# GpSimd's weight sums and low parts are released by their data alone, not by VectorE's place in a slot

## What was changed

Two waits on `g_ready` are taken out of GpSimd's stream. The data waits (raw weights loaded, sums made, high parts made) stay, and so does the order of GpSimd's instructions.

```diff
@@ unit_sums(i, n)
             u = raw_units[n % 2]
             pool.wait_ge(unit_raw_loaded[n % 2], 64 * (2 * i + n // 2) + 64)
-            pool.wait_ge(g_ready, (i + 1) * SLOTS + 4 * n + 2)
             pool.tensor_tensor(out=u[:, 5, :], in0=u[:, 0, :], in1=u[:, 1, :], op=ALU.subtract).then_inc(t_made, 1)
@@ unit_los(i, n, part)
             first, last = ((0, FIRST_PART), (FIRST_PART, PRODUCTS))[part]
             pool.wait_ge(unit_hi, 2 * (i * PIECES + n) + part + 1)
-            pool.wait_ge(g_ready, (i + 1) * SLOTS + 4 * n + 4 + part)
             pool.tensor_tensor(out=unit_los_at[n % 2][:, first:last, :], in0=raw_units[n % 2][:, 1 + first:1 + last, :],
                                in1=f32(unit_his_at[:, 0:last - first, :]), op=ALU.subtract).then_inc(unit_lo, 1)
```

## The computation

```python
h = x @ w_in                       # 512 -> 2048
P = a[0] + a[1]*h + a[2]*h**2 + a[3]*h**3
Q = 1.0 + abs(b[0])*abs(h) + abs(b[1])*h**2
x = (P / (Q + 1e-6)) @ w_out       # 2048 -> 512
out = ((x @ w1) * (x @ w2)) @ w3 @ w_out2
```

## Baseline

| | |
|---|---|
| median of 3 runs | 1060.68 us |
| profiled execution, its own time | 1060.89 us |
| its span in the profile | 1059.1 us |
| TensorE matmul busy | 1043.5 us (99%) |
| VectorE busy | 794.3 us (75%) |
| ScalarE busy | 598.2 us (56%) |
| GpSimd busy | 196.8 us (19%) |
| GpSimd low parts of the units, waiting for VectorE's `nr` | 195.3 us, 32 times |
| GpSimd unit sums, waiting for VectorE's `nr` | 82.0 us, 16 times |

### One profiled run, no edit

The page is one execution under the profiler, slowest core; times in us unless marked ns, Lnnn a source line. Parts: engine busy times, 40 slices in busy tenths (PEclk is TensorE's granted clock), DMA queues, the critical chain, the costliest instruction groups (busy, mean ns, idle before and its releaser), DMA issues.

```text
span 1059.1 us, 16736 instructions
## 1 busy us (share of the span) xinstructions
PE 1043.5 (99%) x6148; PEld 863.0 (81%) x6148; DVE 794.3 (75%) x1169; ACT 598.2 (56%) x985; POOL 196.8 (19%) x196
## 2 busy tenths in 40 slices
PE   7999998999999999999999999999999999999998
PEld 6878877888888888888888888888888888888887
DVE  4159988989989988998998998986664655736660
ACT  4357777877877877877787787832123111411111
POOL 3603332221122121312321202200012001200000
PEclk9999999999999999999999999999999999999999
DMA  9979976111111411231141040154552346423412
GB/s 289 251 170 232 245 206 217 60 44 47 74 55 45 134 62 57 60 114 64 52 141 45 35 184 1 55 194 189 201 206 100 139 145 240 159 103 139 147 63 80
DMA packets 132270, 133.52 MB, mean 126 GB/s; under 512 B 91516, under 2 KB 111996, under 8 KB 126844
## 3 DMA queue, kind: packets, MB, share of 16 engines
q1 hardware_dynamic: 130492, 129.72, 37.8%
q10 hardware_dynamic: 1728, 3.15, 0.8%
HBM read 98.24 MB, written 34.60 MB: 125 GB/s over the span
## 4 chain that ended last, share of the span: by engine, by line
PE 96%; ACT 1%; issue 1%; DVE 1%; DMA 1%; ACTq 0%; SPq 0%; DVEq 0%
PE banks L1612 25%; PE banks L262 24%; PE banks L1672 22%; PE banks L1708 6%; PE banks L1690 6%; PE banks L772 4%; PE banks L791 3%; PE banks L832 2%; PE banks L819 2%; PE banks L810 2%; PE banks L761 1%; PE banks L803 1%; DMA w_raw<-in_moe_w 1%; ACT xt_sb L578 0%; ACT pT L562 0%
## 5 line engine op out<-in xcount | busy, mean ns | idle before, releaser
L262 PE MATMUL banks<-x_hi,weights 128*128 128x512 f32 x768 | 251.8, 390 | 0.0
L1612 PE MATMUL banks<-g_hi,weights 128*128 128x512 f32 x768 | 251.1, 389 | 0.0
L1672 PE MATMUL banks<-weights,ring 128*128 128x512 f32 x1008 | 232.2, 389 | 0.0
L1672 PEld LDWEIGHTS banks<-weights,ring 128*128 128x128 f32 x1008 | 189.3, 188 | 39.2
L1612 PEld LDWEIGHTS banks<-g_hi,weights 128*128 128x128 f32 x768 | 144.2, 188 | 30.0
L262 PEld LDWEIGHTS banks<-x_hi,weights 128*128 128x128 f32 x768 | 144.3, 188 | 29.8
L262 PE MATMUL banks<-x_lo,weights 128*128 128x512 f32 x384 | 149.5, 389 | 0.0
L1612 PE MATMUL banks<-g_lo,weights 128*128 128x512 f32 x384 | 149.5, 389 | 0.0
L1537 DVE TENSOR_TENSOR a<-a,banks 128x512 f32<-128x512 f32 x84 | 57.7, 687 | 63.2 <-PE banks L1672 62.4
L1460 DVE SCALAR_TENSOR_TENSOR sq<-sq,bcoef,habs 128x512 f32<-128x512 f32 x96 | 77.2, 804 | 36.0 <-ACT sq L1274 35.4
L1537 DVE TENSOR_TENSOR b<-b,banks 128x512 f32<-128x512 f32 x84 | 57.5, 685 | 61.8 <-PE banks L1672 61.8
(11 more groups left out here) (119 smaller groups left out, 1585.9 us busy)
## 6 DMA issues: line engine op xcount, KB each, us to landing
ring<-second_mlp_products_dram SPq DMA_DIRECT2D x24, 1792.0 KB, 7.2
v_sb<-in_v SPq DMA_DIRECT2D x44, 160.0 KB
qk_sb<-in_q SPq DMA_DIRECT2D x24, 256.0 KB, 3.7
x_transposed_dram<-y_sb SPq DMA_DIRECT2D x6, 1024.0 KB, 7.1
x_raw<-x_transposed_dram SPq DMA_DIRECT2D x5, 1024.0 KB, 6.4
w_raw<-in_moe_w SPq DMA_DIRECT2D x8, 512.0 KB, 5.3
raw_w<-in_moe_w_in SPq DMA_DIRECT2D x16, 256.0 KB, 3.3
raw_w<-in_moe_w_out SPq DMA_DIRECT2D x16, 256.0 KB, 3.2
```

Source lines behind the costliest of these rows:

```text
L262: last = nc.tensor.matmul(to[:, :], slot[:, m, a, cols], x[:, c, :], start=c == 0 and n == 0, stop=c == KC - 1 and n == 2)
L1612: last = nc.tensor.matmul(bank[4 + c][:, :], slot[:, m, a, cols], g[:, m % G_BUFS, :], start=m == 0 and n == 0, stop=m == SLOTS - 1 and n ...
L1672: last = nc.tensor.matmul(to[:, :], w[:, c, a, RING_OF[n], :], x[:, c, :], start=c == 0 and i == 0, stop=c == 1 and i == 2)
```

## On the chip

About level: a run takes 0.15% more time than it did.

The kernel with the change takes 1063.3 us (median of 20 runs), the kernel before 1061.57 us (20 runs): ratio 1.0015, 95% interval 1.0008 to 1.0021. It is slower by some 1.7 us, not by the 14 us that were forecast.

What follows compares the result with a forecast made beforehand. TensorE was taken to set the pace; low parts 37.2 us plus sums 7.4, less VectorE's spare 27.2 and g_lo's lead 2.6, leave 14.8 us of TensorE waiting for g_lo: 1075 us, range 1060 to 1086.

Steps and rivals of the forecast that it cites:

- nothing is earned by ending GpSimd's waits: On the path to the end: GpSimd's waits for VectorE bound nothing, so removing them saves no time.
- the collision and its place: A low part starts at 476.31 us, just ahead of VectorE's SBUF-only multiplication at 476.54, and holds VectorE there.
- each low part as a delay of its whole length: At VectorE's SBUF-only multiplication: VectorE held for about the whole subtraction, 32 low parts, 37.2 us.
- the sums as a cost of 7.4 us: After the low parts: four sums a piece follow at once, one 0.46 us collision for each of 16 pieces, 7.4 us.
- that spare time takes up the held time: In the four blocks of about 87 us: VectorE can absorb 7.8%, 27.2 us, of the delays.
- the forecast's own sum: Delay left as TensorE waiting for g_lo: 37.2 + 7.4 - 27.2 - 2.6 = 14.8 us.
- Its stated way to no slowdown: VectorE held for half of each subtraction, 22 us within the spare 27.2; time stays 1060.7 us; within 0.5%: chance 0.22.
- The 27.2 us: VectorE's spare time in four blocks: 7.8%, from TensorE busy 71.00 us and VectorE 65.46 in one stretch.
- The lead of `g_lo`: Ahead of the matmul that needs g_lo: 446.54 - 443.97 = 2.6 us, subtracted from the delay.

## Looking back

### Why the prediction was wrong: the direction held, the held time was nearly twice too large

The forecast was 1075 us, 1060 to 1086, by four terms: low parts (GpSimd's subtractions) that hold VectorE for their whole length, 37.2 us; GpSimd's sums, 7.4 us; less VectorE's spare time of 27.2 us in the four blocks; less a lead of 2.6 us of `g_lo` (the low part of `g`, made by VectorE) over TensorE. The kernel took 1063.3 us against 1061.57: slower, as forecast, but by 1.7 us (interval 0.8 to 2.2) and not by 14.

**The main cause of the outcome.** Once GpSimd's low parts wait only for their data, they start beside the middle one of VectorE's three multiplications in a slot (128 hidden units of a block of 512 tokens), and that operation's sum rises from 66.4 to 93.5 us. In all, VectorE is busy for 23.3 us more (817.6 against 794.3), and nearly all of that fits into the time in which it had waited: the idle time ahead of `sq`, the first of VectorE's seven operations of a slot, fell from 36.0 to 13.8 us. TensorE, busy throughout, notices it at one place in each of the four blocks. There ScalarE gets `g` 1.5 us later and copies the block's output banks 1.5 us later, and TensorE, which wants to write those banks, takes 2.91 to 3.05 us for twelve matmuls instead of 2.72. That is 1.09 us in all, and the stretch from TensorE's first to its last products with `g` grew by the same 1.09 us, from 515.43 to 516.52; that loss lies within the interval of 0.8 to 2.2 us for the whole kernel. With the wait kept only for the last of each block's four pieces of weights, just ahead of those copies, VectorE was still busy for 19.1 us more, TensorE's stretch was 515.44 us, and the kernel took 1061.22 us against 1061.86 of the kernel before, with no difference that could be measured. That shows the cause.

**Right: nothing is earned by ending GpSimd's waits.** The 195.3 and 82.0 us of waiting for VectorE went (low parts then waited 243.5 us for ScalarE), and no time came back.

**Right: the collision and its place.** The low part starts ahead of the multiplication that reads SBUF (the memory in which the kernel keeps its operands) alone. In the trace after, that operation takes 1.67 us instead of 0.69 when a 512-column low part, 1.40 us in GpSimd's record, runs beside it. The Trainium skill, in SBUF — State Buffer, section SBUF: two separate sides, says that VectorE (here with two SBUF inputs) and GpSimd share a port pair as an exclusive lock. The trace agrees on the operations: in the kernel before, the two on `poly`, with one input from a PSUM bank, keep their 0.68 and 0.75 us beside a low part of 1.30 us.

**Wrong: each low part as a delay of its whole length.** This is the step that failed, a term mis-sized. VectorE is held for 0.98 us by a low part of 1.40 and for 0.70 us by one of 1.23. Of the 1.40 us, from 477.48 to 478.88, the first 0.28 lie over the end of VectorE's operation before, whose record runs until 477.73, with its next due at 477.76; and the multiplication ends at 479.43, 0.55 us after GpSimd, where it takes 0.69 alone, so the last 0.14 us, by this reading of the records, held nothing. 0.28 + 0.98 + 0.14 = 1.40. Over 16 pieces this gives 16 x 1.68 = 26.9 us instead of 37.2, and the multiplication's rise of 27.1 us agrees. The Trainium skill says in the same section that the lock is held for the whole instruction; the hold that VectorE feels is shorter than GpSimd's record by 0.42 us here.

**Wrong: the sums as a cost of 7.4 us.** Where they follow the low parts, the first two take 0.91 us each, twice their usual 0.46, so it is mostly GpSimd that waits; the last multiplication of VectorE takes 0.83 us instead of 0.75, 16 x 0.08 = 1.3 us in all. What the sums cost depends on where they fall: with their wait alone taken out, VectorE was busy for 5.8 us more, and even so the kernel took 1061.86 us, like the kernel before. Some collisions of before moved as well: with the change `sq` fell by 4.5 us, while VectorE's own `x_lo` rose from 13.0 to 16.4.

**Right: that spare time takes up the held time, though its size was too large.** With 23.3 us in place of 44.6 the forecast's own sum, 23.3 - 27.2 - 2.6, is below nothing. Its stated way to no slowdown, 22 us held within the spare time, with a chance of 0.22 for a time within 0.5%, is close to what came to pass, but in part by luck: the low parts held VectorE for nearly three quarters of their 37.2 us and not for half, and the sums and the moved collisions made up for it. The 27.2 us were TensorE's time less VectorE's, and VectorE cannot fill all of that. With a second GpSimd operation after each low part, TensorE waited mostly for VectorE, which was then busy for 69.40 to 69.70 us in each of four stretches of 71 us. Counted to there, the four stretches had 277.93 - 259.95 = 18.0 us to give, 6.3%, or about 22 us in four blocks of 87 us, an estimate. The change used 16.9 of the 18.0, and so the second operations, which added 19.8 us of busy time, cost 16.8 us of run time.

**Missed: another engine between VectorE and TensorE.** The lead of `g_lo` was taken as the only reserve (2.6 us to a matmul that reads the high part; to the first that reads `g_lo`, at 446.77 us in the timeline before, it is 2.8), and no wait on `g_lo` appeared with the change. The shortest reserve was ScalarE's copy of the output banks, queued behind `g`. In the block looked at, the copies began 2.44 us ahead of TensorE's matmuls on those banks before and 0.67 us with the change, and then the matmuls lost 0.33 us. This is why the kernel is a little slower although the held time nearly fits. A smaller part of the difference in the profiled runs, a wait of 0.5 us of the weight loads for a DMA load of the second network, was 1.0 and 1.2 us long in two kernels that were not slower; its cause stays open.

### What to carry to other kernels

A wait that looks needless may be a schedule: here it held GpSimd's low parts over VectorE's two operations that read PSUM, which kept their 0.68 and 0.75 us. When such a wait goes, price the collision by what the held operation gains in the trace, not by the length of the one that holds it, and set it against the idle time that the engine can really fill. Then look for the shortest reserve along every chain that the held engine feeds, the engine that queues other work behind the held result included: here that one gave way first.

### What the runs showed of the hardware that was not expected

A GpSimd subtraction held VectorE for less than its own record: 0.98 us at 512 columns (1.40 in GpSimd's record) and 0.70 at 384 (1.23). Over VectorE's operations that read PSUM the same subtractions took 1.30 and 1.02 us, and in both sizes the hold was 0.32 us less than that. Two sizes in one kernel show this, and no run tried a third.

An engine that others waited for did not come to 100% in the record: with the second GpSimd operations VectorE stood at 69.41 of 71.00 us, 97.8%, in a stretch in which TensorE was busy for only 67.59.
